# Feature-map attention ahead of two expert layers: the key sums as fp32 products, one head in each half of the array's columns, with GpSimd adding chunks for the feature sums

**Trace summary.** The page is one execution under the profiler, slowest core; times in us unless marked ns, Lnnn a source line. Parts: engine busy times, 40 slices in busy tenths (PEclk is TensorE's granted clock), DMA queues, the critical chain, the costliest instruction groups (busy, mean ns, idle before and its releaser), DMA issues. The chain is left out here.

```text
span 1451.3 us, 35060 instructions
## 1 busy us (share of the span) xinstructions
PE 1413.2 (97%) x10894; PEld 1221.0 (84%) x10894; DVE 773.6 (53%) x1412; ACT 588.8 (41%) x1026; POOL 525.0 (36%) x573
## 2 busy tenths in 40 slices
PE   7999999999899999999999999789999999999997
PEld 6999999999788888888888888678888888888886
DVE  4888888898965233244533234656223454344352
ACT  5788887888423221232421222413112233223231
POOL 3445554555641332332432333443223233232222
PEclk9999999999999999999999999889999999999999
DMA  5544444458344111223322112443211442242211
GB/s 131 120 110 107 100 111 111 106 120 227 106 168 152 45 37 38 45 89 88 111 87 38 45 38 65 126 146 115 90 45 35 161 160 95 100 156 102 95 37 42
DMA packets 180854, 141.65 MB, mean 98 GB/s; under 512 B 131131, under 2 KB 149947, under 8 KB 180160
## 3 DMA queue, kind: packets, MB, share of 16 engines
q1 hardware_dynamic: 156976, 92.43, 22.0%
q0 software_dynamic: 19936, 46.42, 10.8%
q10 hardware_dynamic: 3760, 0.33, 0.2%
HBM read 105.92 MB, written 32.67 MB: 95 GB/s over the span
## 5 line engine op out<-in xcount | busy, mean ns | idle before, releaser
L1748 PE MATMUL bank<-wts,hh 128*128 (+1 forms) x1280 | 327.3, 398 | 1.1 <-ACT hh L872 0.9
L1748 PEld LDWEIGHTS bank<-wts,hh 128*128 128x128 f32 x1280 | 235.7, 189 | 47.7 <-issue 1.6
L872 ACT ACTIVATE hh<-bank 128x512 fp32r<-128x512 f32 x160 | 87.0, 595 | 445.4 <-PE bank L1778 445.4
L1731 PE MATMUL bank<-wts,xh 128*128 (+1 forms) x640 | 257.6, 402 | 9.7 <-issue 5.4
L1733 PE MATMUL bank<-wts,xl 128*128 (+1 forms) x640 | 251.3, 393 | 0.0
L1732 PE MATMUL bank<-wts,xh 128*128 (+1 forms) x640 | 250.6, 392 | 0.0
L1364 DVE TENSOR_SCALAR ys<-bank,pair 128x512 f32<-128x512 f32 x80 | 60.0, 750 | 284.6 <-PE bank L1748 284.6
L1748 PE MATMUL bank<-wts,hl 128*128 (+1 forms) x640 | 172.6, 392 | 0.0
L655 POOL DMA_INDIRECT x_tokens<-ys,pair x43 | 43.8, 1019 | 326.1 <-DVE ys L1364 312.2
L1354 DVE TENSOR_SCALAR hid<-bank 128x512 f32<-128x512 f32 x80 | 55.1, 689 | 193.9 <-PE bank L1733 193.3
L655 POOL DMA_INDIRECT out<-ys,pair x40 | 40.7, 1016 | 312.0 <-DVE ys L1364 292.0
(11 more groups left out here) (289 smaller groups left out, 2366.5 us busy)
## 6 DMA issues: line engine op xcount, KB each, us to landing
raw<-in_moe_w SPq DMA_DIRECT2D x52, 1024.0 KB, 6.4
ks<-in_k SPq DMA_DIRECT2D x64, 128.0 KB, 3.0
qs<-in_q SPq DMA_DIRECT2D x64, 128.0 KB, 3.6
vs<-in_v SPq DMA_DIRECT2D x64, 128.0 KB
x_tokens<-xo SPq DMA_DIRECT2D x32, 256.0 KB, 4.2
wts<-raw POOLq DMA_DIRECT2D x4, 1024.0 KB, 7.9
xin<-x_tokens,pair POOLq DMA_INDIRECT x86, 4.4
bins<-pair,idx POOLq DMA_INDIRECT x83, 3.9
```

Of the source, the lines that this page charges most:

```text
L872: eng.activation(hh[:, half * 4:half * 4 + 4, :].rearrange("p a n -> p (a n)"), src[:, :], ACT.Copy).then_inc(s_hh, 1)
L1731: eng.matmul(dst[:, :], xh[:, c, :], wh, start=c == 0, stop=False)
L1748: last = eng.matmul(b_y[:, :], h_[:, c, :], wts[:, bass.ds(p_, 1), s_, at:at + D], start=c + m + s_ == 0, stop=c + m == FC)
```

**Starting point.**

| | us |
|---|---|
| time, median of 3 runs | 1453.41 (1452.45 to 1454.04) |
| span of the profiled execution | 1451.3 |
| TensorE busy in the span | 1413.2 (97%) |
| VectorE busy | 773.6 (53%) |
| ScalarE busy | 588.8 (41%) |
| GpSimd busy | 525.0 (36%) |
| granted TensorE clock, 120 to 360 us | 1.00 |

**Reference program.**

```python
def phi(x):                                  # x: [8, 8, 576, 64], w_phi: [64, 128]
    proj = np.einsum('bhsd,df->bhsf', x, w_phi)
    proj = proj - np.max(np.abs(proj), axis=-1, keepdims=True)
    return np.concatenate([np.exp(proj), np.exp(-proj)], axis=-1)
q_p, k_p = (phi(q), phi(k))
kv = np.einsum('bhsf,bhsd->bhfd', k_p, v)
z = np.sum(k_p, axis=2)
num = np.einsum('bhsf,bhfd->bhsd', q_p, kv)
den = np.einsum('bhsf,bhf->bhs', q_p, z)[..., None] + 1e-06
attn = num / den
# x: [4608, 512], the 8 heads side by side; then two expert layers of 8 experts,
# each token goes to its best expert: x = gate * (relu(x @ w1[e]) @ w2[e])
```

**Patch.**

- The key exponentials are written once, in fp32. The splits of keys and values are gone.
- The key sums are plain fp32 products. The 64 value columns of head 0 are the weights of the array's left column half (output partitions 0 to 63), those of head 1 of the right half (64 to 127). The part for chunks 0 and 1 stands ahead of the transposes of the shifted queries, the rest behind them.
- The column of ones is gone. GpSimd adds the four key chunks of each head in two steps (`kp2`, `kp1`), and TensorE sums the result, and the shared chunk, over the partitions with products of 32 columns of ones, one for each head and sign (`sum_of_keys`).
- One copy brings sums and feature sums to SBUF (`kvt`), and the spread takes both heads in one product, for each sign and half of the features; one more product with four columns turns the feature sums.
- Beside that, the layout of the buffers changes, and registers are read with bounds.

```diff
@@ -187,14 +188,13 @@
             mt = sb("mt", [P, 2], c=a)
-            kp = sb("kp", [P, 9, 2 * FEAT], c=a)
-            kh = sb("kh", [P, 9, 2 * FEAT], f32r, c=a)
-            kl = sb("kl", [P, 9, 2 * FEAT], f32r, c=a)
-            vh = sb("vh", [P, 9, VP], f32r, c=a)
-            vl = sb("vl", [P, 9, DH], f32r, c=a)
-            kvt = sb("kvt", [VW, 4 * FEAT], c=a)
+            kp = sb("kp", [P, 2, CT, 2 * FEAT], c=a)
+            kp2 = sb("kp2", [P, 2, 2, 2 * FEAT], c=a)
+            kp1 = sb("kp1", [P, 2, 2 * FEAT], c=a)
+            sb("apart", [P, ROOM], c=a)
+            kvt = sb("kvt", [P, 3 * FEAT], c=a)
             kvs = sb("kvs", [P, 2, 2, NW], c=a)
-            msel = sb("msel", [VW, H, XW], c=a)
+            msel = sb("msel", [P, PPB, 2, GW], c=a)
             lgp = [sb(f"lgp{n}", [P, CT, H, E], c=a) for n in range(2)]
...
@@ -205,7 +205,7 @@
             tl = [sb(f"tl{n}", [P, 2, DH], c=a) for n in range(3)]
-            vs = [sb(f"vs{n}", [P, 9, VW], c=a) for n in range(3)]
+            vs = [sb(f"vs{n}", [P, 9, DH], c=a) for n in range(3)]
 
...
@@ -456,17 +452,6 @@
 
-            def split_v(i):
-
-                r = i % 3
-                eng.wait_ge(s_load[r], loaded(i))
-                if i:
-                    eng.wait_ge(s_kv, 2 * i)
-                eng.tensor_copy(vh[:, :, 0:VW], vs[r][:, :, :]).then_inc(s_vh, 1)
-                eng.wait_ge(s_vh, i + 1)
-                eng.tensor_tensor(vl[:, :, :], vs[r][:, :, 0:DH], vh[:, :, 0:DH].bitcast(f32), ALU.subtract
-                                  ).then_inc(s_vs, 1)
-
             psteps = 0
...
@@ -475,11 +460,13 @@
 
-            def low_shared(i):
+            def sum_keys(i):
 
                 eng.wait_ge(s_kexp, 2 * i + 2)
-                eng.tensor_tensor(kl[:, MAIN, :], kp[:, MAIN, :], kh[:, MAIN, :].bitcast(f32), ALU.subtract
-                                  ).then_inc(s_kls, 1)
+                if i:
+                    eng.wait_ge(s_z, i)
+                step(eng.tensor_tensor(kp2[:, :, :, :], kp[:, :, 0:2, :], kp[:, :, 2:4, :], ALU.add))
+                eng.tensor_tensor(kp1[:, :, :], kp2[:, :, 0, :], kp2[:, :, 1, :], ALU.add).then_inc(s_ksum, 1)
 
...
@@ -603,6 +588,7 @@
                     locate_early(i // PPB - 1)
+                sum_keys(i)
                 b, part = i // PPB - 2, (PARTS if i < PAIRS - PPB else LAST_PARTS)[i % PPB]
...
@@ -610,7 +596,6 @@
                     soon_ids()
-                low_shared(i)
                 if i % PPB == 1 and i > PPB:
...
@@ -744,10 +729,9 @@
 
-            def evict_kvt(i, h):
-                eng.wait_ge(s_kv, 2 * i + h + 1)
-                eng.activation(kvt[:, 2 * h * FEAT:2 * (h + 1) * FEAT], (p_k, p_t)[h][0:VW, 0:2 * FEAT], ACT.Copy
-                               ).then_inc(s_kvt, 1)
+            def evict_kvt(i):
+                eng.wait_ge(s_z, i + 1)
+                eng.activation(kvt[:, :], p_k[:, 0:3 * FEAT], ACT.Copy).then_inc(s_kvt, 1)
 
...
@@ -764,19 +748,18 @@
 
-            def exp_k(i, h, dst, sign):
+            def exp_k(i, h, sign):
 
                 part, ready = ((slice(0, MAIN), s_dk), (slice(MAIN, 9), s_dt))[h]
-                done = s_kh if dst is kh else s_kexp
-                if dst is kh and sign == 1:
+                if sign == 1:
                     eng.wait_ge(ready, i + 1)
                     if i:
-                        eng.wait_ge(s_kl, 2 * i)
-                        eng.wait_ge(s_kls, i)
+                        eng.wait_ge(s_z, i)
                 half = slice(0, FEAT) if sign == 1 else slice(FEAT, 2 * FEAT)
-                last = eng.activation(dst[:, part, half], dk[:, part, :], ACT.Exp, scale=float(sign))
+                last = eng.activation(kp[:, :, :, :].rearrange("p h c f -> p (h c) f")[:, part, half], dk[:, part, :],
+                                      ACT.Exp, scale=float(sign))
                 if sign == -1:
-                    last.then_inc(done, 1)
+                    last.then_inc(s_kexp, 1)
 
...
@@ -795,18 +778,22 @@
             eng.wait_ge(s_warm, 1)
-            eng.activation(kvt[:, 0:2], mt[0:VW, :], ACT.Copy)
+            eng.activation(kvt[:, 0:2], mt[:, :], ACT.Copy)
             for a, src in enumerate((k, q)):
                 for h in range(2):
                     eng.dma_start(tl[0][h * TAIL:(h + 1) * TAIL, a, :], src[0, h, MAIN * P:S, :]).then_inc(s_q0, 16)
             eng.dma_start(cst1[:, :], const[:, 0:CW1]).then_inc(s_const1, 16)
             eng.wait_ge(s_set, 1)
-            eng.dma_start(msel[0:DH, :, VW:XW], w_gate1.rearrange("(h d) e -> d h e", h=H)).then_inc(s_wg, 16)
+            for h in range(2):
+                eng.dma_start(msel[h * DH:(h + 1) * DH, :, h, DH:GW],
+                              w_gate1.rearrange("(j h d) e -> d h j e", h=2, d=DH)[:, h]).then_inc(s_wg, 16)
             eng.wait_ge(s_const, 16)
             evict_xk(0)
             evict_xq(0)
-            for h in range(H):
-                eng.activation(msel[:, h, 0:VW], c_("ident")[0:VW, 0:VW], ACT.Copy).then_inc(s_msel, 1)
+            for h in range(2):
+                lanes = slice(h * DH, (h + 1) * DH)
+                for j in range(PPB):
+                    eng.activation(msel[lanes, j, h, 0:DH], c_("ident")[lanes, lanes], ACT.Copy).then_inc(s_msel, 1)
             eng.wait_ge(s_const1, 16)
...
@@ -814,24 +801,20 @@
                 if i:
-                    for h in range(2):
-                        evict_kvt(i - 1, h)
+                    evict_kvt(i - 1)
                 if i < PAIRS:
-                    exp_k(i, 0, kh, 1)
+                    exp_k(i, 0, 1)
                 if i:
                     evict_kvs(i - 1)
                 if i + 1 < PAIRS:
                     evict_xk(i + 1)
                 if i < PAIRS:
-                    exp_k(i, 0, kh, -1)
-                    exp_k(i, 0, kp, 1)
-                    exp_k(i, 0, kp, -1)
+                    exp_k(i, 0, -1)
                 if i % PPB == 2 and i > PPB:
                     route_exp(i // PPB - 1)
                 if i < PAIRS:
-                    for dst in (kh, kp):
-                        for sign in (1, -1):
-                            exp_k(i, 1, dst, sign)
+                    for sign in (1, -1):
+                        exp_k(i, 1, sign)
                 if i + 1 < PAIRS:
...
@@ -986,12 +968,6 @@
 
-            def low_k(i, h):
-                part = slice(5 * h, 5 * h + MAIN)
-                eng.wait_ge(s_kexp, 2 * i + h + 1)
-                eng.tensor_tensor(kl[:, part, :], kp[:, part, :], kh[:, part, :].bitcast(f32), ALU.subtract
-                                  ).then_inc(s_kl, 1)
-
             def shift_tails(i):
...
@@ -1025,11 +1001,11 @@
                 den, rec = rden[:, 0, :, :], rden[:, 1, :, :]
-                eng.tensor_scalar(den.unsqueeze(3), src[:, :, :, DH:VW], 1e-6, None, ALU.add).then_inc(s_den, 1)
+                eng.tensor_scalar(den.unsqueeze(3), src[:, :, :, GW:XW], 1e-6, None, ALU.add).then_inc(s_den, 1)
                 eng.wait_ge(s_den, 2 * i + 1)
                 eng.reciprocal(rec, den).then_inc(s_den, 1)
                 eng.wait_ge(s_den, 2 * i + 2)
-                eng.tensor_tensor(lgp[b % 2][:, :, hb:hb + 2, :].rearrange("p c h e -> p h c e"), src[:, :, :, VW:XW],
+                eng.tensor_tensor(lgp[b % 2][:, :, hb:hb + 2, :].rearrange("p c h e -> p h c e"), src[:, :, :, DH:GW],
                                   rec.unsqueeze(3).broadcast_to([P, 2, CT, E]), ALU.mult).then_inc(s_lgp, 1)
...
@@ -1138,7 +1114,6 @@
                     shift_q(i)
-                    low_k(i, 0)
                 else:
...
@@ -1149,8 +1124,6 @@
                     pick_first(0)
-                if i < PAIRS:
-                    low_k(i, 1)
                 if i:
...
@@ -1576,56 +1548,52 @@
 
-            def gather_kv(i, h):
-
-                dst = (p_k, p_t)[h][0:VW, 0:2 * FEAT]
-                first = 2 * i + h + 1
-                if h == 0:
-                    eng.wait_ge(s_vs, i + 1)
+            def gather_kv(i, chunks):
+
+                r = i % 3
+                if chunks[0] == 0:
+                    eng.wait_ge(s_load[r], loaded(i))
                     if i:
                         eng.wait_ge(s_kvs, i)
-                    else:
-                        eng.wait_ge(s_set, 1)
-                elif i + 1 < PAIRS:
-                    eng.wait_ge(s_xq, i + 2)
-                eng.wait_ge(s_kh, first)
-
-                def tiles(m, v_, k_):
-                    for c in range(MAIN):
-                        eng.matmul(dst[0:v_.shape[2], :], v_[:, 4 * h + c, :], k_[:, 5 * h + c, :],
-                                   start=m == 0 and c == 0, stop=False)
-
-                tiles(0, vh[:, :, 0:VW], kh)
-                tiles(1, vl, kh)
-                eng.wait_ge(s_kl, first)
-                tiles(2, vh[:, :, 0:VW], kl)
-
-            def shared_tile(i):
-
-                dst = [bank[0:VW, 0:2 * FEAT] for bank in (p_k, p_t)]
```

(99 more changed lines are left out.)

**Outcome.** Change in run time: +2.0%.

| | before | after |
|---|---|---|
| time, median, us | 1453.41 (1452.45 to 1455.6) | 1482.24 (1481.08 to 1490.09) |
| ratio to before | | 1.0205, 95% interval 1.0182 to 1.0228 |
| span of the profiled execution, us | 1451.3 | 1488.3 |
| a usual pair of heads on TensorE, us | 11.2 | 11.91 |
| start of the last pair's key projection, us | 363.76 | 391.52 |

The kernel became 29 us slower, where 26 us less was forecast. The profiled execution of after is the longest of the five (1490.09 us); it has some 8 us more than the median. So the cause is read from the length of a usual pair (11.91 us there and 11.91 to 11.92 in that other kernel) and from the medians.

The account below looks back on a forecast made before the run. TensorE was taken to bound the attention stage: 4.1 us removed and 3.2 us added save 0.9 us a pair, 29 us in 32 pairs, less 3 us for waits, giving 1427 us, between 1414 and 1441.

Parts of the forecast that it names:

- The sum: TensorE's pair of heads in the attention stage: 4.1 us removed, 3.2 us added, 0.9 us saved a pair.
- TensorE bounds the stage: Attention stage: TensorE is busy 60.00 of 60 us, VectorE 52.55, ScalarE 49.52, so only TensorE's own time counts.
- Two products that stream different keys into the two column halves of the array run side by side: New gather and column sums on TensorE: paired products overlap, so 16 gather records of 256 columns take 1.8 us.
- the way to the slower side: Without side-by-side products, gather 3.6 and sums 1.8 us: 6.2 us replace 4.1 a pair, about 1520 us; slower had chance 0.09.
- The old gather, shared tile and spread, 4.1 us, go: TensorE, each pair: removing the fp32r gather saves 2.99 us, the shared tile's products 0.43, the old spread 0.73.
- The new gather, 1.8 us, and 0.3 for its shared tile: TensorE, each pair: 16 fp32 records of 256 columns, two side by side, add 1.8 us; the shared tile 0.3 us.
- The column sums that make the feature sums, 0.6 us: TensorE, each pair: 16 records of 128 columns, 0.9 us two at a time, 0.45 four at a time; 0.6 taken.
- The new spread, 0.5 us: TensorE, each pair: the new spread is 10 records and adds 0.5 us.
- Every other group stays as it is: TensorE's untouched groups in a pair: no change in their time was put in the sum; not stated outright.
- 0.1 us a pair is lost to waits: Attention stage: GpSimd's additions and query exponentials starting behind part of the gather give back 0.1 us a pair, 3 us.
- GpSimd's additions of the key chunks take 3.5 us and just fit: GpSimd, each pair: 1,536 elements take about 3.5 us and are needed some 4.3 us after the last key exponential starts.

Follow-up runs that it names:

- that other kernel: The kernel after, with VectorE's low parts of the first expert's weights held until GpSimd has added the last pair's keys: 1478.75 us, 1.0171 of before.

**Why the prediction was wrong.**

**The main cause.** TensorE bounds the attention stage, and its usual pair of heads grew from 11.21 to 11.91 us instead of falling to about 10.3. The sum missed by some 1.6 us a pair: the new groups (gather, column sums, spread) take 4.2 us where 3.2 were put, and the groups that the change did not touch take 0.6 us more, where nothing was put. The new way of the feature sums costs 0.90 us of each pair: with GpSimd's additions and TensorE's column sums left out, the pair took 11.01 us. The fp32 gather and the rest of the change save only 0.20 us a pair against before (11.01 against 11.21). The 0.70 us that the pair grew by are, in 31 steps from pair to pair, 22 us of the 29.

**What was left out of the sum: turns.** A pair after has twelve changes between products on the full array, on half or a quarter of its columns, or on half of its rows, where before it has five. At each one the weights of the next group begin to load only with its first product, where within a form they load ahead of it, under the products in flight; at nine of the twelve the trace shows it as 0.17 to 0.39 us without a load, while the matmul row has no idle time. By the Trainium skill, "TensorEngine Tiling (Array Packing)", section "Key Properties", changing the tiling mode drains TensorE, and the trace agrees. The price was measured alone: moving five transposes of the kernel before in between two parts of the numerator, with no work added, made a pair longer by 0.22 us for two turns, and by 0.53 us for four (11.21, 11.43 and 11.74 us); joining the two parts of the gather in the kernel after made it shorter by 0.30 us for two turns fewer (11.91 to 11.61, 1473.22 us in all). That is 0.11 to 0.15 us a turn, each between the full array and half of its columns. Seven more turns are then 0.8 to 1.1 us a pair; this product is an estimate from those numbers, and it is between half and two thirds of the 1.6 us that the sum missed. The price of a turn to a quarter of the columns, or of the rows alone, was not measured, and neither was how the rest splits between the forms.

**The steps of the prediction, one by one.**

- *TensorE bounds the stage.* Right: VectorE and ScalarE lost a third of their busy time (52.55 to 36.38 and 49.52 to 33.31 of 60 us) and nothing came of it.
- *Two products that stream different keys into the two column halves of the array run side by side.* Right. The new gather's first eight records of 256 columns take 1.01 us, 126 ns each with the turn; one alone runs for 376 ns to its modelled end. That they would not run side by side, and the kernel take 1520 us, was the way to the slower side that the prediction named. It did not come to pass; the kernel was slower for another reason.
- *The old gather, shared tile and spread, 4.1 us, go.* Right to 0.1: 2.98 + 0.43 + 0.66 = 4.07 us. The old spread was put at 0.73, which is the length of its record; from its start to the next start it takes 0.66.
- *The new gather, 1.8 us, and 0.3 for its shared tile.* Mis-sized: 2.61 us, split in two parts by the transposes, with a turn at each end of both and one inside the second, where its last four products use half of the rows.
- *The column sums that make the feature sums, 0.6 us.* Mis-sized: 0.70 us for themselves, 0.90 with what they add to the key projection ahead of them and the query projection behind them, each with a turn between.
- *The new spread, 0.5 us.* Mis-sized at 0.89 measured: 0.64 us for the four products of 144 columns and 0.25 us for one product of four columns on the full array.
- *Every other group stays as it is.* Not said, but taken, and this is the largest single miss: the untouched groups took 0.59 us more, the key projection 1.09 instead of 0.91 us, the transposes of the shifted queries 1.02 instead of 0.85.
- *0.1 us a pair is lost to waits.* Not in a usual pair, where TensorE's row has none. Every fourth pair has one, as told below.
- *GpSimd's additions of the key chunks take 3.5 us and just fit.* Right in the stage (2.36 + 1.26 us, no wait of TensorE for them), wrong at its end: the last pair's took 4.39 + 3.19 us, since they and VectorE's three subtractions of the first expert's weights ran one at a time. Those took 2.25, 4.43 and 3.35 us where each takes 2.2 alone, and the five instructions ended 2.20, 2.15, 1.12 and 2.16 us after one another. TensorE waited 5.89 us, and its granted clock, 1.00 in the stage, averaged 0.91 over the stretch from 400 to 460 us. With those subtractions held back the additions took 2.35 + 1.28 us again and the kernel 1478.75 us, 3.5 us less; against before that is 1.0171 (1.0154 to 1.0188) beside 1.0205 (1.0182 to 1.0228), so the size of this part is uncertain. The long wait was seen in the slowest execution of the kernel after alone. The Trainium skill, "GPSIMD Engine Reference", section "Architecture", says that GpSimd and VectorE share their ports to SBUF; the rows agree with it.
- *The registers read with bounds were left out of the sum.* With these reads alone the kernel before took 1456.73 us, 2.8 us more, all in the expert layers.

The parts, from different traces and medians, come to about 31 us beside the 29 measured: 22 for the usual pair, 2.8 for the bounded reads, 3.5 at the end, and some 3 for every fourth pair, which takes 12.5 us in the typical case after (12.1 to 16.5 in its trace) and 11.3 before. In the trace of after, TensorE has a wait in six of these seven pairs: 0.3 us for ScalarE's copy of the spread in three, and 0.8 to 2.8 us for a load of values in the other three. Without the feature sums most of these pairs take 11.2 us. What delays the copy and the loads was not tried.

**What to carry to other kernels.**

Where products of different shape stand next to each other on a full TensorE, price each change of the part of the array that they use (here 0.11 to 0.15 us between full and half columns), and order them so that equal forms stand together; splitting a group to cover a wait can cost more than the wait. A row's busy time hides this price, so read a group from its start to the start of the next, and look at the gaps in the weight loads. An eight-product reduction that frees other engines is no gain when the engine that it is put on is the bound one: 0.90 us a pair for the feature sums here, that came along in the same products, as a 65th column, before.

**What the runs showed of the hardware.**

- A turn between the full array and half of its columns costs TensorE 0.11 to 0.15 us (pairs of 11.21, 11.43 and 11.74 us with none, two and four more), and turns show in the weight loads alone (0.17 to 0.39 us idle at nine of twelve); fp32r products with weights of 65 and of 64 columns, one behind the other, show none: 0.47 us for four of each before.
- A full-array product with four columns costs 0.25 us between two other groups.
- GpSimd's addition of 1,024 elements takes 2.36 us beside VectorE's work on PSUM and 4.39 us beside its subtraction of two SBUF tensors, of which one goes from 2.2 to 4.43 us. The ends of the five instructions show one running at a time. Where GpSimd's addition began first, even a VectorE step on five elements took 2.36 us instead of 0.20.
- Registers read with bounds in the expert layers cost 2.8 us in this kernel (1.0019 of before, 1.0009 to 1.0028).
